# Three blocks of 512 columns for six of 256 in the second MLP of a fused linear-attention kernel

## Chip, cores and metric

One core of a Trainium2 chip. The metric is the device time of one execution in microseconds; the median of three runs stands for a kernel.

## The reference

A recurrent attention feeds two MLPs. With 1536 tokens and 384 features between the parts:

```python
x = attention(r, k, v, w, u)                 # 2 x 768 tokens, 8 heads of 48
xn = x / sqrt(mean(x*x) + 1e-6) * rms_g      # first MLP
x = (silu(xn @ w_gate) * (xn @ w_val)) @ w_out      # 384 -> 1536 -> 384
return ((x @ w_a) * (x @ w_b)) @ w_out2             # second MLP, same sizes
```

All inputs and outputs are float32.

## The kernel before

Everything stays on the chip between the parts, with the features on the 128 partitions and the tokens along the columns. The tokens are cut into NQ = 6 blocks of N = 256 columns. An item is one pass of one block through one MLP: items 0 to 5 are the first MLP, items 6 to 11 the second. Each item has NJ = 12 steps, one for each 128 of the 1536 hidden features. The attention of block n + 1 is worked off in pieces between the steps of item n (items 0 to 4), and the weights of the second MLP are loaded and split during item 5.

Each float32 operand of the MLPs is split into a high part, rounded to float32r, and a low part, the rest. A product is then three matmuls into the same PSUM bank (`three`, L839): high weights by high data, high by low, low by high. A step of item n has 27 matmuls, nine each for the gate product (`g_ps`), the value product (`v_ps`) and the down product (`o_ps`). Every matmul takes other weights, so every one has a weight load of 128 columns.

The order on each engine is written out by hand, and semaphores connect the engines. With i = 12 n + j, step i of the engines is:

- TensorE (L883): `up` into `g_ps`, `up` into `v_ps`, then `down` of step i - 1. Before the gate product it waits until `gated` of step i - 1 has been read out of `g_ps`, before the value product until `hid` of step i - 1 has read `v_ps`, and in `down` (L853) until `h_lo` is written; at j = 0 also for the split of `x` and for the copies of `o_ps`.
- ACT (L543): `gated` from `g_ps` (SiLU in the first MLP, a copy in the second), then `h_hi` from `hid`. At j = 0 and 1 it copies the finished `o_ps` into `x2` (L522), and at j = 8 to 10 it splits the high part of the next item's `x` (L515). In item 5 it also splits second-MLP weights (L420), the last three at j = 11.
- DVE (L685): `hid` = `v_ps` times `gated`, then `h_lo` = `hid` - `h_hi`; at j = 8 to 10 the low part of the next item's `x` (L676), and the low parts of weights.
- SP (L361 to L367): a store of each finished item of the second MLP; the last item goes in three stores, one for each `o_ps` bank.

`gated` and `hid` have two buffers of 256 columns, `h_hi` and `h_lo` three, `x_hi` and `x_lo` two (one for even, one for odd items). The PSUM banks hold 512 columns each, of which 256 are used. Items 7 to 10 run in a hardware loop of two rounds with two items each (`every_block`, L232); all other items are straight code.

Of the kernel before, what the change touches and what calls it, by code (L numbers as in the profile page):

```python
# [19 lines left out]
N = B * C  # L20
# [8 lines left out]
KD = DM // P  # L29
NJ = DFF // P  # L30
ITEMS = 2 * NQ
NH = 3
# [76 lines left out]
def build(nc, r_t, k_t, w_t, v_s, u_col, g_col, shape_consts, wts1, wts2, out):  # L109
    ctx = ExitStack()  # L110
    with ctx:
# [117 lines left out]
        def step_n(n, j):  # L229
            return n * NJ + j + 1  # L230

        def every_block(queue, step):  # L232


            for n in range(NQ + 1):
                for j in range(NJ):
                    step(n, j, 0)
            with queue.Fori(0, NQ - 3, 2) as ahead:
                for n in (NQ + 1, NQ + 2):
                    for j in range(NJ):  # L240
                        step(n, j, ahead)
            for j in range(NJ):
                step(ITEMS - 1, j, 0)

        def block_cols(q):
            return bass.ds(q * N, N)

# [43 lines left out]
        def _(sp):  # L291
# [69 lines left out]
            for q in range(NQ - 1):  # L361
                sp.wait_ge(o_copied, KD * (NQ + q + 1))
                sp.dma_start(out[:, q], x2[:, :, q * N:(q + 1) * N]).then_inc(stored, 16)
            for m in range(KD):
                sp.wait_ge(o_copied, KD * (ITEMS - 1) + m + 1)
                sp.dma_start(out[:, NQ - 1, m], x2[:, m, (NQ - 1) * N:NQ * N]).then_inc(stored, 16)
            sp.wait_ge(stored, 16 * (NQ - 1 + KD))  # L367

# [50 lines left out]
        def _(act):  # L419
# [94 lines left out]

            def split_x_hi(n, src, i, ahead=0):  # L515
                if n < NQ:
                    act.wait_ge(xn_done, KD * n + i + 1)
                if n >= 2 and i == 0:
                    act.wait_ge(val_done, step_n(n - 2 + ahead, NJ - 1))
                nc.scalar.activation(x_hi[:, n % 2, i], src[:, i], ACT.Copy).then_inc(xhi_done, 1)  # L520

            def copy_out(n, ms, ahead):  # L522

                if n < ITEMS - 1:
                    act.wait_ge(out_done, step_n(n + ahead, NJ - 1))
                if n == 0:
                    wait_split(act, NSTEPS - 1)
                cols = block_cols(n % NQ + ahead)
                for m in ms:
                    if n == ITEMS - 1:  # L530
                        act.wait_ge(last_out, m + 1)
                    nc.scalar.activation(x2[:, m, cols], o_ps[m][:, 0:N], ACT.Copy)\
                      .then_inc(o_copied, 1)
# [9 lines left out]
            def step(n, j, ahead):  # L543
                later = ahead * NJ
                i = n * NJ + j
                act.wait_ge(gate_done, i + 1 + later)
                if i >= 2:
                    act.wait_ge(hid_done, i - 1 + later)
                nc.scalar.activation(gated[:, i % 2], g_ps[:, 0:N], ACT.Silu if n < NQ else ACT.Copy)\  # L549
                  .then_inc(gated_done, 1)  # L550
                if n + 1 < NQ:
                    attention(n + 1, 3 * j)
                if n and j == 1:
                    copy_out(n - 1, range(1, KD), ahead)
                act.wait_ge(hid_done, i + 1 + later)
                if i >= NH:
                    act.wait_ge(out_done, i - NH + 1 + later)
                nc.scalar.activation(h_hi[:, i % NH], hid[:, i % 2], ACT.Copy).then_inc(hhi_done, 1)  # L558
                if n + 1 < NQ:
                    attention(n + 1, 3 * j + 1)  # L560
                    attention(n + 1, 3 * j + 2)
                if n and j == 0:
                    copy_out(n - 1, (0,), ahead)
                if NQ - 1 <= n < ITEMS - 1 and NJ - KD - 1 <= j < NJ - 1:
                    q = n + 1 - NQ
                    split_x_hi(n + 1, x2[:, :, block_cols(q + ahead)], j - NJ + KD + 1, ahead)
                for s in splits_at(i):
                    split_hi(s)

            every_block(act, step)  # L570
            copy_out(ITEMS - 1, range(KD), 0)


        @block.vector
        def _(dve):
# [99 lines left out]

            def split_x_lo(n, src, i, ahead=0):  # L676
                dve.wait_ge(xhi_done, KD * (n + ahead) + i + 1)
# [7 lines left out]
            def step(n, j, ahead):  # L685
                later = ahead * NJ
                i = n * NJ + j
                if n + 1 < NQ:
                    attention(n + 1, 3 * j)

                dve.wait_ge(gated_done, i + 1 + later)
                dve.wait_ge(val_done, i + 1 + later)
                if i >= 2:
                    dve.wait_ge(hhi_done, i - 1 + later)
                nc.vector.tensor_tensor(hid[:, i % 2], v_ps[:, 0:N], gated[:, i % 2], ALU.mult)\  # L695
# [3 lines left out]
                dve.wait_ge(hhi_done, i + 1 + later)  # L699
                nc.vector.tensor_tensor(h_lo[:, i % NH], hid[:, i % 2], h_hi[:, i % NH].bitcast(F32),  # L700
                                        ALU.subtract).then_inc(hlo_done, 1)
                if n + 1 < NQ:
                    attention(n + 1, 3 * j + 2)
                if NQ - 1 <= n < ITEMS - 1 and NJ - KD - 1 <= j < NJ - 1:
                    q = n + 1 - NQ
                    split_x_lo(n + 1, x2[:, :, block_cols(q + ahead)], j - NJ + KD + 1, ahead)
# [4 lines left out]
            every_block(dve, step)  # L711


        @block.tensor
        def _(pe):
# [128 lines left out]

            def up(n, j, mat, bank, ahead):
                for k in range(KD):
                    if j == 0 and mat == 0:
                        pe.wait_ge(xlo_done, KD * (n + ahead) + k + 1)
                    last = three(bank[:, 0:N], (slice(None), mat, j), slice(k * P, (k + 1) * P),
                                 x_hi[:, n % 2, k], x_lo[:, n % 2, k], k == 0, k == KD - 1)  # L850
                return last

            def down(i, ahead):  # L853
                n, j = divmod(i, NJ)
                pe.wait_ge(hlo_done, i + 1 + ahead * NJ)
                for m in range(KD):
                    if j == 0 and n:
                        pe.wait_ge(o_copied, KD * (n - 1 + ahead) + m + 1)
# [23 lines left out]

            def step(n, j, ahead):  # L883
                later = ahead * NJ
                i = n * NJ + j
                weights(n, j, "up")
                if i:
                    pe.wait_ge(gated_done, i + later)
                up(n, j, 0, g_ps, ahead).then_inc(gate_done, 1)
                if n + 1 < NQ:  # L890
                    attention(n + 1, 3 * j)
                if i:
                    pe.wait_ge(hid_done, i + later)
                up(n, j, 1, v_ps, ahead).then_inc(val_done, 1)
                if n + 1 < NQ:
                    attention(n + 1, 3 * j + 1)
                if i:
                    pn, pj = divmod(i - 1, NJ)
                    weights(pn, pj, "down")
                    down(i - 1, ahead)  # L900
                if n + 1 < NQ:
                    attention(n + 1, 3 * j + 2)

            every_block(pe, step)
            down(ITEMS * NJ - 1, 0)


# [54 lines left out]
```

## Time and profile before

| | |
|---|---|
| median of three runs | 614.79 us |
| all three | 614.79, 616.66, 613.46 us |
| the profiled execution: its own time | 617.28 us |
| the profiled execution: its span | 615.5 us |
| TensorE matmuls: busy | 585.8 us, 7136 instructions |
| DVE busy | 322.4 us |
| ACT busy | 262.6 us |
| mean granted TensorE clock | 0.963 |

The span runs from the first to the last instruction of the profiled execution; its own time is the device time of the same execution, 1.8 us more. Busy times are added up over the span; matmuls overlap one another in the records, and their ends are modelled, so that the distance between two starts says more than a duration. A granted clock of 1.00 is TensorE's full 2.4 GHz, 0.50 is 1.2 GHz.

### The profile page before, as it was taken

The numbers are of one execution on the slowest core, as the hardware profiler recorded it, in microseconds if no ns is written. First come the engines' busy times: TensorE is split into PE (matmuls) and PEld (weight loads), VectorE is DVE, ScalarE is ACT, GpSimd is POOL, SyncE is SP. The second block draws the span as 40 slices with busy tenths as digits, with TensorE's granted clock in tenths as the row PEclk, the third lists the DMA queues.
The fourth block names the chain that finished last, engine by engine and source line by source line (L and its number), as shares of the span: only waits on it lengthen the run. The fifth ranks groups of instructions, "written<-read, shape, count | busy, mean of one in ns | idle before, by whom it ended". The sixth has DMA issues, their size and how long they took to land.

```text
span 615.5 us, 16852 instructions
## 1 busy us (share of the span) xinstructions
PE 585.8 (95%) x7136; PEld 560.7 (91%) x7136; DVE 322.4 (52%) x692; ACT 262.6 (43%) x625; POOL 97.1 (16%) x137
## 2 busy tenths in 40 slices
PE   5588979899999999999999999999999999999997
PEld 5477879889998998899889999999999999999997
DVE  4949945794679269547945467332232322323222
ACT  3163485428434652753375456233232332323322
POOL 4614325143024104401410000000000000000000
PEclk8559979999999999999999999999999999999999
DMA  8125244011210201020001900000000000000000
GB/s 222 32 63 190 72 125 122 2 33 28 63 32 3 62 28 34 9 81 3 4 4 27 426 14 1 1 2 28 1 0 28 2 26 0 0 26 0 27 1 26
DMA packets 14723, 28.43 MB, mean 46 GB/s; under 512 B 1856, under 2 KB 9472, under 8 KB 13888
## 3 DMA queue, kind: packets, MB, share of 16 engines
q1 hardware_dynamic: 14256, 26.88, 13.7%
q8 instruction: 51, 0.84, 0.6%
q10 hardware_dynamic: 400, 0.58, 0.4%
q14 instruction: 16, 0.13, 0.1%
HBM read 24.51 MB, written 2.36 MB: 44 GB/s over the span
## 4 chain that ended last, share of the span: by engine, by line
PE 83%; DVE 7%; ACT 4%; issue 3%; DMA 2%; SPq 1%; DVEq 0%; ACTq 0%
PE v_ps L841 9%; PE o_ps L841 9%; PE g_ps L841 8%; PE v_ps L842 8%; PE v_ps L843 8%; PE g_ps L842 8%; PE g_ps L843 8%; PE o_ps L843 8%; PE o_ps L842 8%; DVE arena L604 3%; PE a_ps L757 2%; PE a_ps L776 2%; PE y_ps L811 1%; PE y_ps L807 1%; PE a_ps L765 1%
## 5 line engine op out<-in xcount | busy, mean ns | idle before, releaser
L695 DVE TENSOR_TENSOR hid<-v_ps,gated 128x256 f32<-128x256 f32 x144 | 61.1, 424 | 186.8 <-PE v_ps L843 150.9
L558 ACT ACTIVATE h_hi<-hid 128x256 fp32r<-128x256 f32 x144 | 60.1, 417 | 181.7 <-DVE hid L695 181.6
L841 PE MATMUL o_ps<-h_hi,w_hi 128*128 128x256 f32 x432 | 126.7, 293 | 3.5 <-DVE w_lo L280 2.7
L841 PE MATMUL g_ps<-x_hi,w_hi 128*128 128x256 f32 x432 | 126.3, 292 | 0.8 <-DVE w_lo L280 0.8
L841 PE MATMUL v_ps<-x_hi,w_hi 128*128 128x256 f32 x432 | 125.4, 290 | 0.4 <-DVE hid L695 0.4
L842 PE MATMUL g_ps<-x_lo,w_hi 128*128 128x256 f32 x432 | 122.5, 284 | 0.0
L843 PE MATMUL g_ps<-x_hi,w_lo 128*128 128x256 f32 x432 | 122.5, 283 | 0.0
L843 PE MATMUL o_ps<-h_hi,w_lo 128*128 128x256 f32 x432 | 122.4, 283 | 0.0
L842 PE MATMUL o_ps<-h_lo,w_hi 128*128 128x256 f32 x432 | 122.4, 283 | 0.0
L842 PE MATMUL v_ps<-x_lo,w_hi 128*128 128x256 f32 x432 | 122.1, 283 | 0.0
L843 PE MATMUL v_ps<-x_hi,w_lo 128*128 128x256 f32 x432 | 122.0, 282 | 0.0
L549 ACT ACTIVATE gated<-g_ps 128x256 f32<-128x256 f32 x144 | 55.1, 383 | 126.2 <-PE g_ps L843 125.8
L604 DVE TENSOR_TENSOR arena<-arena 48x256 f32<-48x256 f32 x164 | 89.0, 543 | 15.0 <-PE a_ps L736 11.8
L700 DVE TENSOR_TENSOR h_lo<-hid,h_hi 128x256 fp32r<-128x256 f32 x144 | 64.2, 446 | 53.8 <-ACT h_hi L558 52.9
L841 PEld LDWEIGHTS o_ps<-h_hi,w_hi 128*128 128x128 f32 x432 | 82.8, 192 | 7.2 <-DVE w_lo L280 3.0
L396 POOL TENSOR_TENSOR arena<-arena 112x256 f32<-112x256 f32 x84 | 65.6, 782 | 131.8 <-PE a_ps L736 69.8
L841 PEld LDWEIGHTS v_ps<-x_hi,w_hi 128*128 128x128 f32 x432 | 82.5, 191 | 3.5 <-issue 1.8
L841 PEld LDWEIGHTS g_ps<-x_hi,w_hi 128*128 128x128 f32 x432 | 83.0, 192 | 2.3 <-DVE w_lo L280 1.1
L842 PEld LDWEIGHTS g_ps<-x_lo,w_hi 128*128 128x128 f32 x432 | 83.2, 193 | 0.1
L843 PEld LDWEIGHTS g_ps<-x_hi,w_lo 128*128 128x128 f32 x432 | 83.1, 192 | 0.0
L842 PEld LDWEIGHTS o_ps<-h_lo,w_hi 128*128 128x128 f32 x432 | 83.1, 192 | 0.0
L843 PEld LDWEIGHTS o_ps<-h_hi,w_lo 128*128 128x128 f32 x432 | 83.0, 192 | 0.0
(68 smaller groups left out, 697.7 us busy)
## 6 DMA issues: line engine op xcount, KB each, us to landing
x<-wts SPq DMA_DIRECT2D x18, 384.0 KB, 5.0
arena<-wts SPq DMA_DIRECT2D x6, 1152.0 KB, 12.1
arena<-w_t SPq DMA_DIRECT2D x6, 448.0 KB, 3.9
arena<-r_t SPq DMA_DIRECT2D x12, 192.0 KB, 3.7
arena<-v_s SPq DMA_DIRECT2D x6, 384.0 KB, 3.5
arena<-k_t SPq DMA_DIRECT2D x5, 448.0 KB, 3.6
out<-x SPq DMA_DIRECT2D x5, 384.0 KB, 2.5
arena<-arena SPq DMA_DIRECT2D x36, 16.0 KB, 2.2
```

What stands on the lines that cost most here:

```text
L396: nc.gpsimd.tensor_tensor(e, e, totals(L, c, 1, slice(0, ROWS)), ALU.mult)\
L549: nc.scalar.activation(gated[:, i % 2], g_ps[:, 0:N], ACT.Silu if n < NQ else ACT.Copy)\
L558: nc.scalar.activation(h_hi[:, i % NH], hid[:, i % 2], ACT.Copy).then_inc(hhi_done, 1)
L604: last = nc.vector.tensor_tensor(o, o, totals(L, c, 0, rows), ALU.mult)
L695: nc.vector.tensor_tensor(hid[:, i % 2], v_ps[:, 0:N], gated[:, i % 2], ALU.mult)\
L700: nc.vector.tensor_tensor(h_lo[:, i % NH], hid[:, i % 2], h_hi[:, i % NH].bitcast(F32), ALU.subtract).then_inc(hlo_done, 1)
L757: last = nc.tensor.matmul(o.rearrange("p (h b l) -> p h b l", h=2, l=L), kk[:, g, s:s + T], odd_cols(rr[:, g, :, s:s + T], L), start=True, ...
L765: last = nc.tensor.matmul(o.rearrange("p (h l) -> p h l", h=2), kk[:, g, s:s + L], rr[:, g, :, s + L:s + 2 * L], start=True, stop=True)
L776: last = nc.tensor.matmul(a_ps[c][:, p * C:p * C + ROWS], kk[:, c * PAIRS + p, :], ident[0:ROWS, 0:ROWS], start=True, stop=True)
L841: nc.tensor.matmul(o, w_hi[w][:, f], hi, start=start, stop=False)
L842: nc.tensor.matmul(o, w_hi[w][:, f], lo, start=False, stop=False)
L843: return nc.tensor.matmul(o, w_lo[w][:, f], hi, start=False, stop=stop)
```

## The change

The second MLP becomes three items (6 to 8) of N2 = 512 columns; the first keeps its six of 256. The buffers stay as they are and are used whole: `gated`, `hid`, `x_hi` and `x_lo` with both halves as one, `h_hi` and `h_lo` with two of their three slots. So from item 6 on there is one buffer of each, and the waits follow: `gated` waits for the `hid` before it, `hid` for the `h_lo` before it, `h_hi` for the `down` before it. The split of the next `x` moves from j = 8 to 10 to j = 11, on ACT between `gated` and `h_hi`, on DVE between `hid` and `h_lo`, and waits for the last value product of the running item; for item 6 the first half is still split at j = 8 to 10 of item 5, the second half at j = 11. The hardware loop is gone, all nine items are straight code. The output has its features ahead of the tokens, and SP stores items 6 and 7 whole and item 8 in three stores.

```diff
+N2 = 2 * N
+ITEMS = NQ + NQ * N // N2
...
+        def every_block(step):
+            for n in range(ITEMS):
                 for j in range(NJ):
-                    step(n, j, 0)
-            with queue.Fori(0, NQ - 3, 2) as ahead:
-                for n in (NQ + 1, NQ + 2):
...
+                    step(n, j)
+        def width(n):
+            return N if n < NQ else N2
+        def xlo_n(n, k):
+            return KD * n + k + 1 + (KD if n >= NQ else 0)
+        def hid_at(i):
+            return hid[:, i % 2] if i < NQ * NJ else hid[:, :, :].rearrange("p b t -> p (b t)")
+        def h_at(h, i):
+            return h[:, i % NH] if i < NQ * NJ else h[:, :, :].rearrange("p b t -> p (b t)")[:, 0:N2]
+        def x_at(x, n, k):
+            return x[:, n % 2, k] if n < NQ else x[:, :, k]
...
+            def split_item_hi(n, i):
+                act.wait_ge(val_done, step_n(n - 1, NJ - 1))
+                if n == NQ:
+                    nc.scalar.activation(x_hi[:, 1, i], x2[:, i, N:2 * N], ACT.Copy).then_inc(xhi_done, 1)
+                else:
+                    src = x2[:, i, item_cols(n)].rearrange("p (b t) -> p b t", b=2)
+                    nc.scalar.activation(x_hi[:, :, i], src, ACT.Copy).then_inc(xhi_done, 1)
...
@@ ACT, step @@
-                if i >= 2:
-                    act.wait_ge(hid_done, i - 1 + later)
+                if i >= NQ * NJ:
+                    act.wait_ge(hid_done, i)
+                elif i >= 2:
+                    act.wait_ge(hid_done, i - 1)
...
+                if NQ - 1 <= n < ITEMS - 1 and j == NJ - 1:
+                    for k in range(KD):
+                        split_item_hi(n + 1, k)
+                act.wait_ge(hid_done, i + 1)
+                if i >= NQ * NJ:
+                    act.wait_ge(out_done, i)
+                elif i >= NH:
+                    act.wait_ge(out_done, i - NH + 1)
+                nc.scalar.activation(h_at(h_hi, i), hid_at(i), ACT.Copy).then_inc(hhi_done, 1)
...
@@ DVE, step @@
+                if i >= NQ * NJ:
+                    dve.wait_ge(hlo_done, i)
+                elif i >= 2:
+                    dve.wait_ge(hhi_done, i - 1)
...
+                if NQ - 1 <= n < ITEMS - 1 and j == NJ - 1:
+                    for k in range(KD):
+                        split_item_lo(n + 1, k)
...
@@ TensorE, up and down @@
-                        pe.wait_ge(xlo_done, KD * (n + ahead) + k + 1)
-                    last = three(bank[:, 0:N], (slice(None), mat, j), slice(k * P, (k + 1) * P),
-                                 x_hi[:, n % 2, k], x_lo[:, n % 2, k], k == 0, k == KD - 1)
+                        pe.wait_ge(xlo_done, xlo_n(n, k))
+                    last = three(bank[:, 0:width(n)], (slice(None), mat, j), slice(k * P, (k + 1) * P),
+                                 x_at(x_hi, n, k), x_at(x_lo, n, k), k == 0, k == KD - 1)
...
-                    last = three(o_ps[m][:, 0:N], (slice(None), 2, j), slice(m * P, (m + 1) * P),
-                                 h_hi[:, i % NH], h_lo[:, i % NH], j == 0, j == NJ - 1)
+                    last = three(o_ps[m][:, 0:width(n)], (slice(None), 2, j), slice(m * P, (m + 1) * P),
+                                 h_at(h_hi, i), h_at(h_lo, i), j == 0, j == NJ - 1)
```

## Rows read from the trace of the kernel before

**Rows 1.** Page: busy us, share and instructions; granted clock in 40 slices (tenths).

```profile
PE 585.8 (95%) x7136; PEld 560.7 (91%) x7136; DVE 322.4 (52%) x692; ACT 262.6 (43%) x625; POOL 97.1 (16%) x137
...
PEclk8559979999999999999999999999999999999999
```

**Rows 2.** Page: chain of work that ended last, shares of the span by engine.

```profile
PE 83%; DVE 7%; ACT 4%; issue 3%; DMA 2%; SPq 1%; DVEq 0%; ACTq 0%
```

**Rows 3.** Windows: busy us of each engine (instructions), clock, DMA share, GB/s.

```profile
core 0: us, PE busy (x) PEld busy (x) DVE busy (x) ACT busy (x) POOL busy (x), PEclk, DMA share, GB/s
...
85.50:92.00 6.50, 6.10 (x28) 5.88 (x30) 3.69 (x5) 4.74 (x11) 2.75 (x2) 0.50 0.77 224
...
377.45:610.70 233.25, 233.25 (x1946) 233.23 (x1944) 70.81 (x163) 70.56 (x182) 0.00 (x0) 1.00 0.03 9
```

**Rows 4.** Timeline, TensorE, second MLP: start us, duration us, engine, line, operation.

```profile
400.01 0.28 PE L843 MATMUL o_ps<-h_hi,w_lo 128*128 128x256 f32 x1
400.13 0.28 PE L841 MATMUL g_ps<-x_hi,w_hi 128*128 128x256 f32 x1
```

**Rows 5.** Timeline, TensorE, the stretch at half clock (two records left out).

```profile
87.14 0.41 PE L843 MATMUL o_ps<-h_hi,w_lo 128*128 128x256 f32 x1
...
87.78 0.41 PE L843 MATMUL o_ps<-h_hi,w_lo 128*128 128x256 f32 x1
```

**Rows 6.** Timeline, weight loads of one attention product at full clock, eight merged.

```profile
153.89 0.98 PEld L776 LDWEIGHTS a_ps<-consts,arena 112*128 112x128 f32 x8
```

**Rows 7.** Timeline and line view (minimum/median/maximum ns) around the mean-square matmul, L819.

```profile
L819 PE MATMUL y_ps<-arena,ones x12: 377/379/796, 41.2 to 325.4; 112*128 112x256 f32 x12
...
325.18 0.59 PE L819 MATMUL y_ps<-arena,ones 112*128 112x256 f32 x2
...
325.40 0.19 PEld L841 LDWEIGHTS g_ps<-x_hi,w_hi 128*128 128x128 f32 x1
325.61 0.19 PEld L842 LDWEIGHTS g_ps<-x_lo,w_hi 128*128 128x128 f32 x1
```

**Rows 8.** Groups by line, wide ACT and DVE passes: busy us, mean ns | idle.

```profile
L438 ACT ACTIVATE w_hi<-arena 128x768 fp32r<-128x768 f32 x18 | 14.4, 829 | 0.0
...
L494 ACT ACTIVATE arena<-y_ps 112x512 f32<-112x512 f32 x12 | 7.2, 600 | 0.0
...
L280 DVE TENSOR_TENSOR w_lo<-arena,w_hi 128x768 fp32r<-128x768 f32 x18 | 16.7, 956 | 3.6 <-ACT w_hi L438 3.6
```

**Rows 9.** Timeline of the end, TensorE, ACT and DVE; in brackets the idle before.

```profile
610.61 0.28 PE L843 MATMUL o_ps<-h_hi,w_lo 128*128 128x256 f32 x1
611.30 0.39 PE L841 MATMUL o_ps<-h_hi,w_hi 128*128 128x256 f32 x1 [0.41 <-DVE h_lo L700]
...
612.36 0.28 PE L843 MATMUL o_ps<-h_hi,w_lo 128*128 128x256 f32 x1
...
610.36 0.42 ACT L558 ACTIVATE h_hi<-hid 128x256 fp32r<-128x256 f32 x1 [1.21 <-DVE hid L695]
611.96 1.09 ACT L532 ACTIVATE x<-o_ps 128x256 f32<-128x256 f32 x3 [1.18 <-PE o_ps L843]
...
610.81 0.43 DVE L700 TENSOR_TENSOR h_lo<-hid,h_hi 128x256 fp32r<-128x256 f32 x1 [0.48 <-ACT h_hi L558]
```

**Rows 10.** Groups by line in the second MLP (377.4 to 612.7 us).

```profile
L695 DVE TENSOR_TENSOR hid<-v_ps,gated 128x256 f32<-128x256 f32 x72 | 30.6, 425 | 126.7 <-PE v_ps L843 122.0 <-ACT gated L549 4.7
...
L678 DVE TENSOR_TENSOR x_lo<-x,x_hi 128x256 fp32r<-128x256 f32 x15 | 6.4, 424 | 0.0
L520 ACT ACTIVATE x_hi<-x 128x256 fp32r x12 | 4.8, 402 | 0.0
```

**Rows 11.** Page: DMA issues, number, KB of each, median us from issue to landing.

```profile
out<-x SPq DMA_DIRECT2D x5, 384.0 KB, 2.5
...
out<-x SPq DMA_DIRECT2D x3, 128.0 KB, 1.8
```

**Rows 12.** Timeline, TensorE: the wait ahead of the stretch at half clock.

```profile
85.90 0.58 PE L841 MATMUL o_ps<-h_hi,w_hi 128*128 128x256 f32 x1 [2.74 <-DVE w_lo L280]
```

More of the change, by code:

```diff
@@ L30 @@
 NJ = DFF // P
-ITEMS = 2 * NQ
+N2 = 2 * N
+ITEMS = NQ + NQ * N // N2
 NH = 3
@@ L230, in step_n, with item_cols, gated_at @@
             return n * NJ + j + 1
-        def every_block(queue, step):
-            for n in range(NQ + 1):
+        def every_block(step):
+            for n in range(ITEMS):
                 for j in range(NJ):
-                    step(n, j, 0)
-            with queue.Fori(0, NQ - 3, 2) as ahead:
-                for n in (NQ + 1, NQ + 2):
[L240 to L246, printed above, removed]
+                    step(n, j)
+        def width(n):
+            return N if n < NQ else N2
+        def item_cols(n):
+            return slice(n * N, (n + 1) * N) if n < NQ else slice((n - NQ) * N2, (n - NQ + 1) * N2)
+        def xlo_n(n, k):
+            return KD * n + k + 1 + (KD if n >= NQ else 0)
+        def gated_at(i):
+            return gated[:, i % 2] if i < NQ * NJ else gated[:, :, :].rearrange("p b t -> p (b t)")
+        def hid_at(i):
[4 more added lines that the diff above has]
+            return x[:, n % 2, k] if n < NQ else x[:, :, k]
         def odd_cols(ap, L):
@@ L360, in _ @@
                   .then_inc(raw2_in[t], 16)
-            for q in range(NQ - 1):
-                sp.wait_ge(o_copied, KD * (NQ + q + 1))
-                sp.dma_start(out[:, q], x2[:, :, q * N:(q + 1) * N]).then_inc(stored, 16)
+            for n in range(NQ, ITEMS - 1):
+                sp.wait_ge(o_copied, KD * (n + 1))
+                sp.dma_start(out[:, :, item_cols(n)], x2[:, :, item_cols(n)]).then_inc(stored, 16)
             for m in range(KD):
                 sp.wait_ge(o_copied, KD * (ITEMS - 1) + m + 1)
-                sp.dma_start(out[:, NQ - 1, m], x2[:, m, (NQ - 1) * N:NQ * N]).then_inc(stored, 16)
-            sp.wait_ge(stored, 16 * (NQ - 1 + KD))
+                sp.dma_start(out[:, m, item_cols(ITEMS - 1)], x2[:, m, item_cols(ITEMS - 1)])\
+                  .then_inc(stored, 16)
+            sp.wait_ge(stored, 16 * (ITEMS - 1 - NQ + KD))
         @block.gpsimd
@@ L513, in with_bonus, with split_x_hi @@
                 last.then_inc(bonus_done, 1)
-            def split_x_hi(n, src, i, ahead=0):
+            def split_x_hi(n, src, i):
                 if n < NQ:
@@ L531, in copy_out @@
                         act.wait_ge(last_out, m + 1)
-                    nc.scalar.activation(x2[:, m, cols], o_ps[m][:, 0:N], ACT.Copy)\
+                    nc.scalar.activation(x2[:, m, item_cols(n)], o_ps[m][:, 0:width(n)], ACT.Copy)\
                       .then_inc(o_copied, 1)
@@ L542, in _, with step @@
                     split_hi(EARLY_HI.index(k))
-            def step(n, j, ahead):
-                later = ahead * NJ
+            def step(n, j):
                 i = n * NJ + j
-                act.wait_ge(gate_done, i + 1 + later)
-                if i >= 2:
-                    act.wait_ge(hid_done, i - 1 + later)
-                nc.scalar.activation(gated[:, i % 2], g_ps[:, 0:N], ACT.Silu if n < NQ else ACT.Copy)\
+                act.wait_ge(gate_done, i + 1)
+                if i >= NQ * NJ:
+                    act.wait_ge(hid_done, i)
+                elif i >= 2:
+                    act.wait_ge(hid_done, i - 1)
+                nc.scalar.activation(gated_at(i), g_ps[:, 0:width(n)], ACT.Silu if n < NQ else ACT.Copy)\
                   .then_inc(gated_done, 1)
@@ L553, in step @@
                 if n and j == 1:
[L554 to L558, printed above, removed]
+                    copy_out(n - 1, range(1, KD))
+                if NQ - 1 <= n < ITEMS - 1 and j == NJ - 1:
[7 more added lines that the diff above has]
+                nc.scalar.activation(h_at(h_hi, i), hid_at(i), ACT.Copy).then_inc(hhi_done, 1)
                 if n + 1 < NQ:
@@ L562, in step @@
                 if n and j == 0:
[L563 to L566, printed above, removed]
+                    copy_out(n - 1, (0,))
+                if n == NQ - 1 and NJ - KD - 1 <= j < NJ - 1:
+                    split_x_hi(NQ, x2[:, :, 0:N], j - NJ + KD + 1)
                 for s in splits_at(i):
                     split_hi(s)
-            every_block(act, step)
-            copy_out(ITEMS - 1, range(KD), 0)
+            every_block(step)
+            copy_out(ITEMS - 1, range(KD))
         @block.vector
@@ L674, in attention, with split_item_lo, split_x_lo @@
                     split_x_lo(q, xr, k - SPLIT_AT)
-            def split_x_lo(n, src, i, ahead=0):
-                dve.wait_ge(xhi_done, KD * (n + ahead) + i + 1)
+            def split_item_lo(n, i):
+                dve.wait_ge(xhi_done, xlo_n(n, i))
+                if n == NQ:
+                    nc.vector.tensor_tensor(x_lo[:, 1, i], x2[:, i, N:2 * N], x_hi[:, 1, i].bitcast(F32),
+                                            ALU.subtract).then_inc(xlo_done, 1)
+                else:
+                    src = x2[:, i, item_cols(n)].rearrange("p (b t) -> p b t", b=2)
+                    nc.vector.tensor_tensor(x_lo[:, :, i], src, x_hi[:, :, i].bitcast(F32), ALU.subtract)\
+                      .then_inc(xlo_done, 1)
+            def split_x_lo(n, src, i):
+                dve.wait_ge(xhi_done, KD * n + i + 1)
                 nc.vector.tensor_tensor(x_lo[:, n % 2, i], src[:, i], x_hi[:, n % 2, i].bitcast(F32),
@@ L684, in _, with step @@
                     split_lo(EARLY_LO.index(k))
-            def step(n, j, ahead):
-                later = ahead * NJ
+            def step(n, j):
                 i = n * NJ + j
@@ L689, in step @@
                     attention(n + 1, 3 * j)
[L691 to L695, printed above, removed]
+                dve.wait_ge(gated_done, i + 1)
+                dve.wait_ge(val_done, i + 1)
+                if i >= NQ * NJ:
+                    dve.wait_ge(hlo_done, i)
+                elif i >= 2:
+                    dve.wait_ge(hhi_done, i - 1)
+                nc.vector.tensor_tensor(hid_at(i), v_ps[:, 0:width(n)], gated_at(i), ALU.mult)\
                   .then_inc(hid_done, 1)
@@ L698, in step @@
                     attention(n + 1, 3 * j + 1)
-                dve.wait_ge(hhi_done, i + 1 + later)
-                nc.vector.tensor_tensor(h_lo[:, i % NH], hid[:, i % 2], h_hi[:, i % NH].bitcast(F32),
+                if NQ - 1 <= n < ITEMS - 1 and j == NJ - 1:
+                    for k in range(KD):
+                        split_item_lo(n + 1, k)
+                dve.wait_ge(hhi_done, i + 1)
+                nc.vector.tensor_tensor(h_at(h_lo, i), hid_at(i), h_at(h_hi, i).bitcast(F32),
                                         ALU.subtract).then_inc(hlo_done, 1)
@@ L703, in step @@
                     attention(n + 1, 3 * j + 2)
-                if NQ - 1 <= n < ITEMS - 1 and NJ - KD - 1 <= j < NJ - 1:
-                    q = n + 1 - NQ
-                    split_x_lo(n + 1, x2[:, :, block_cols(q + ahead)], j - NJ + KD + 1, ahead)
+                if n == NQ - 1 and NJ - KD - 1 <= j < NJ - 1:
+                    split_x_lo(NQ, x2[:, :, 0:N], j - NJ + KD + 1)
                 for s in splits_at(i):
@@ L709, in step @@
                         split_lo(s)
-            every_block(dve, step)
+            every_block(step)
         @block.tensor
@@ L881, in _, with step @@
             keep_warm(WARM_BETWEEN)
-            def step(n, j, ahead):
-                later = ahead * NJ
+            def step(n, j):
                 i = n * NJ + j
@@ L887, in step @@
                 if i:
-                    pe.wait_ge(gated_done, i + later)
-                up(n, j, 0, g_ps, ahead).then_inc(gate_done, 1)
+                    pe.wait_ge(gated_done, i)
+                up(n, j, 0, g_ps).then_inc(gate_done, 1)
                 if n + 1 < NQ:
@@ L892, in step @@
                 if i:
-                    pe.wait_ge(hid_done, i + later)
-                up(n, j, 1, v_ps, ahead).then_inc(val_done, 1)
+                    pe.wait_ge(hid_done, i)
+                up(n, j, 1, v_ps).then_inc(val_done, 1)
                 if n + 1 < NQ:
@@ L899, in step @@
                     weights(pn, pj, "down")
-                    down(i - 1, ahead)
+                    down(i - 1)
                 if n + 1 < NQ:
                     attention(n + 1, 3 * j + 2)
-            every_block(pe, step)
-            down(ITEMS * NJ - 1, 0)
+            every_block(step)
+            down(ITEMS * NJ - 1)
 def token_major(a):
@@ L955 @@
     aps = [nc.dram_tensor(n, a.shape, F32, kind="ExternalInput").ap() for n, a in arrays.items()]
-    out = nc.dram_tensor("out", [P, NQ, KD, N], F32, kind="ExternalOutput").ap()
+    out = nc.dram_tensor("out", [P, KD, NQ * N], F32, kind="ExternalOutput").ap()
     build(nc, *aps, out)
     res = run_bass_kernel_spmd(nc, [arrays], core_ids=[0]).results[0]["out"]
-    y = res.reshape(P, NQ, KD, B, C).transpose(3, 1, 4, 2, 0)
+    y = res.reshape(P, KD, NQ, B, C).transpose(3, 2, 4, 1, 0)
     return np.ascontiguousarray(y.reshape(B * S, DM))
```

15 lines of the change are left out of this document (7 added, 8 removed).

## The prediction

> **What bounds the kernel now.** I read the busy table and the 40 slices first: TensorE is busy 95% of the span, and from the middle of the run every slice is full at full clock [rows 1]. The chain of work that ended last agrees: 83% of it is TensorE [rows 2]. The change touches only the second MLP, so I then cut that stage out by windows. From 377.45 us, where its first gate matmul starts, to 610.70 us TensorE has no gap at all; DVE and ACT work 30% of that stretch, and the granted clock is 1.00, which is the 2.4 GHz level [rows 3]. The code puts 72 steps of 27 matmuls = 1944 there (two more records reach over the edges). So the stage lasts as long as TensorE's instruction stream, and only two things can move the end: the time from one matmul's start to the next's (the pitch), and waits that open a gap in the stream.
>
> The pitch is read from start times, because the ends of matmuls are modelled. It is 400.13 - 400.01 = 0.120 us for 256 columns [rows 4], and 1944 x 0.120 = 233.28 us is the whole stage, up to 610.73. The question is how 0.120 is made up. The same matmuls have also run at the clock's other level: in a stretch granted 0.50, that is 1.2 GHz [rows 3], three pitches take 87.78 - 87.14 = 0.64, so 0.2133 each [rows 5]. That is 256 columns at 1.2 GHz with nothing on top. Were 0.120 all column time, it would have doubled to 0.240; were a fixed 0.0133 added to every matmul, 0.227 would stand there. So the columns need 0.1067 at full clock, and the other 0.0133 appears only when a matmul is that short. The likely source is the weight load under it: loads of the same 128 columns, under matmuls that stream a little less, follow each other at (0.98 - 0.19) / 7 = 0.113 [rows 6], so 0.1067 is less than a load and its hand-over need.
>
> **The change, part by part.** *Wider matmuls.* 1944 matmuls of 256 columns become 972 of 512, with the same 128-column load each. Column time is 512 / 2.4 GHz = 0.2133, as long as in the half-clock rows, where the load was fully covered. No full-clock row has a 512-column float32r matmul. The nearest are plain float32 matmuls of 256 columns, whose records I take for two passes over them (an estimate: 379 ns a record against 0.28 us for one float32r pass): of two records, the first starts at 325.18, the load behind them at 325.40, and the next at 325.61 [rows 7]: 0.22 and 0.21 for 512 columns, a 128-column load under each. Bounds: 0.2133 (nothing added) and 0.2267 (the 0.0133 stays). I take 0.216, between the two nearest rows.
>
> The Trainium skill has another figure in "TensorE: Matmul & The Clock Gate", section "Back-to-back issue gap": a sustained 131 ns for each pair of weight load and 512-column matmul. By it the 972 matmuls would end 972 x 0.085 = 83 us earlier still; the rows 0.2133, 0.21 and 0.22 disagree, being columns divided by clock.
>
> The stage then goes: 9 matmuls of the last narrow block that fall into its first step, 9 x 0.120 = 1.08; and 963 of 512 columns up to the last wait, 963 x 0.216 = 208.01.
>
> *One buffer in place of two.* At 512 columns `gated`, `hid`, `x_hi` and `x_lo` have no second half, and `h_hi`/`h_lo` lose their three slots. First the durations. A 512-column ACT pass is 0.60 from PSUM [rows 8]; from SBUF it lies between 0.42 at 256 columns and 0.829 at 768, so 0.62; a DVE pass lies between 0.43 and 0.956, so 0.69 [rows 8, 9]. ACT starts 0.31 after the last matmul's start at 256 columns (last copy: 613.05 - 0.38 = 612.67, against 612.36 [rows 9]), so 0.42 at 512.
>
> Inside a step, `h_hi` now waits until the `down` before has read the old one, and behind it on ACT stands the next `gated`. From the last `down` matmul's start: 0.42, `h_hi` 0.62, hand-over 0.03, `h_lo` 0.69, hand-over 0.06 = 1.82, which is 1.61 after TensorE has moved on. But TensorE moves on to 18 matmuls of the next gate and value products, 3.89 us. The wait is covered with 2.28 to spare; `gated` is not due on ACT before 1.94 + 0.20, when `h_hi` is long done, and the two late copies of `o_ps`, queued behind that `gated`, are ready 1.62 and 2.22 after the gate's last matmul starts and due at 2.81 and 3.46. `hid` now waits for the `h_lo` before it, but that stands ahead of it on DVE anyway, and `gated` for the `hid` before it, some three microseconds old by then. Cost: nothing; uncovered, the wait would cost 1.61 in each step (a rival, below).
>
> At the two seams between wide blocks the split of the next `x` can only start when the last value product is read. Cover: 9 `down` matmuls, so TensorE comes 2.16 after that product's last start. ACT 0.42 + 0.62; DVE is held by `hid` till about 1.15, then 0.69 and 0.06: ready at 1.90, 0.26 to spare; parts two and three come 0.69 apart, against 0.65 for TensorE's use, and still fit. At the seam into the stage the second half has 256 columns and the cover is 9 x 0.120: ready at 0.38 + 0.42 + 0.42 + 0.06 = 1.28 from `hid` or `x_hi`, then `x_lo` [rows 10], TensorE there at 1.20. I charge 0.10 (0 to 0.5). Three weight splits queued behind it on ACT and DVE slip by 0.4; their first reader is ten steps away.
>
> *The end.* Here nothing stands between the last two `down`s. Now TensorE goes idle from 610.73 to 611.30, 0.57 [rows 9]; after, it is the 1.61 from above: +1.04. The last copy is +0.22 (0.60 for 0.38) and its release +0.11. The last stores carry 256 KB instead of 128: between 1.8 for 128 KB and 2.5 for 384 KB [rows 11] lies +0.35 for one, and with three close together up to 0.7; I take 0.5.
>
> *The rest.* The loop becomes straight code: nine blocks are laid out instead of ten, and the old loop's turns left no gap in the stage [rows 3], so neither a gain nor a loss. Fewer ACT and DVE instructions, and SP's two earlier stores of 768 KB where five of 384 KB stood, lie beside TensorE and are worth nothing.
>
> **The sum**, in the profiled execution: 377.45 + 0.10 + 1.08 + 208.01 = 586.64, + 1.61 idle = 588.25; the last matmul starts at 588.25 + 0.10 (start after idle, as now) + 8 x 0.216 = 590.08 instead of 612.36. Behind it stand 615.5 - 612.36 = 3.14 now, 3.14 + 0.11 + 0.22 + 0.5 = 3.97 then: 594.05, which is 21.45 less. That execution took 617.28, 2.5 more than the median of 614.79; taken off the median, it leaves 593.3.
>
> **The rivals.** *A fixed cost per matmul* (7%). The 0.0133 belongs to every matmul and merely was hidden at half clock. Pitch 0.2267, 972 x 0.0107 = 10.4 more: 603.7. For it: no such matmul is in the trace; against it: 0.21 and 0.22 at full clock.
>
> *The change doesn't do what it says* (2%). The moving operand `x` is now two pieces of 256 columns; if each piece pays like a matmul, or the float32r stream really runs at 0.120 per 256, the pitch is 0.240 and only the new waits remain: 593.3 + 972 x 0.024 = 616.6, the same as now. The half-clock rows speak against it.
>
> *The single buffer gets into the stream* (3%), the one that ends slower. It decides where the chain `down` to `h_hi` to `h_lo` to `down`, 1.61, outgrows the 3.89 of cover; at 3.89 + 21.45 / 36 = 4.49 the gain is gone, and if an order of waits that I overlooked took the cover away, 35 steps would show 1.61 each: 593.3 + 56.4 = 649.7. Against it: ACT and DVE work 30% of the stage now, and the code has both products between.
>
> The Trainium skill's page "Trainium Kernel Development and Optimization", section "Best Practices", says that consistent bubbles can mean that SBUF or PSUM ran out. By that rule this rival would look like a gap of one length in each step; the trace of before has none.
>
> *The clock falls in the longer idle at the end* (3%). It fell once, in a stretch whose wait was 2.74 [rows 3, 12]; at 0.50 the last 9 matmuls cost 9 x 0.21 = 1.9 more: 595.2.
>
> *The page's 131 ns* (1%): 593.3 - 82.6 = 510.7.
>
> **How the numbers follow.** The forecast has 84%. Its own spread: pitch 0.2133 gives -2.6 and 0.220 gives +3.9; the runs before spread from -1.3 to +1.9 about their median. That makes 589.4 to 599, which takes in the clock rival; what is left out is 13% of rivals and a few per cent of the forecast. A difference of 0.5% is about what a measurement of this kernel can tell from none; on the faster side of it lie the forecast, the fixed cost, the clock and the page, 95%; within it 2%; beyond on the slower side 3%.
>
> **What would show it.** Right: 512-column matmuls 0.215 to 0.218 apart from 377.5 on, loads hidden, no gap until about 586.6, then one of 1.6 before the last nine, and a last matmul near 590. A pitch of 0.227 shows the fixed cost, 0.240 that nothing was won; a gap in every step, ended by `h_lo`, shows the single buffer; a gap at the seams ended by `x_lo` shows that I mis-sized the splits. The forecast hangs on one price that no full-clock row has, the 512-column float32r matmul.

## The result and the profile after

| | before | after |
|---|---|---|
| median | 615.55 us (4 runs) | 606.23 us (4 runs, 605.95 to 606.87) |
| ratio, 95% interval | | 0.9854 [0.9824, 0.9884] |
| the profiled execution: its own time, span | 617.28, 615.5 | 606.24, 604.4 |
| TensorE matmuls: busy, instructions | 585.8, 7136 | 571.1, 6164 |

The change is faster by 1.5%, on the side that was forecast, but it wins 9.3 us where 21.5 were forecast, and 606.23 lies outside the range of 589.4 to 599.

The first two rows are windows of the changed kernel, with the columns of [rows 3]. The others are its TensorE timeline: two starts in mid-stage, which answer to [rows 4], and the seam where the 512-column stage begins.

```profile
377.78:597.28 219.50, 219.50 (x973) 181.71 (x972) 57.28 (x84) 53.90 (x92) 0.00 (x0) 1.00 0.02 8
597.28:604.40 7.12, 2.52 (x10) 1.61 (x9) 0.69 (x1) 2.42 (x4) 0.00 (x0) 1.00 0.30 110
...
399.17 0.39 PE L885 MATMUL v_ps<-x_hi,w_lo 128*128 128x512 f32 x1
399.40 0.39 PE L883 MATMUL o_ps<-h_hi,w_hi 128*128 128x512 f32 x1
...
377.52 0.28 PE L885 MATMUL o_ps<-h_hi,w_lo 128*128 128x256 f32 x1
377.78 0.47 PE L883 MATMUL g_ps<-x_hi,w_hi 128*128 128x512 f32 x1
```

TensorE still has no gap in the stage: 219.50 of 219.50 us busy, at full clock. So everything hangs on the pitch, and that is 0.23 in the rows, over the whole stage (219.50 - 1.08) / 963 = 0.2268. It was forecast at 0.216, with 0.2267 as the upper bound: the stage lasts as long as the rival "a fixed cost per matmul" has it.

The end, answering to [rows 9] (same columns, with the DVE and ACT rows behind TensorE's), the waits of ACT, DVE and TensorE between 340 and 605 us (total, times, longest), and the stores, answering to [rows 11]:

```profile
597.05 0.39 PE L885 MATMUL o_ps<-h_hi,w_lo 128*128 128x512 f32 x1
598.95 0.50 PE L883 MATMUL o_ps<-h_hi,w_hi 128*128 128x512 f32 x1 [1.50 <-DVE h_lo L743]
...
600.90 0.40 PE L885 MATMUL o_ps<-h_hi,w_lo 128*128 128x512 f32 x1
...
597.54 0.63 ACT L587 ACTIVATE h_hi<-hid 128x512 fp32r<-128x512 f32 x1 [3.54 <-PE o_ps L885]
599.95 1.99 ACT L555 ACTIVATE x<-o_ps 128x512 f32<-128x512 f32 x3 [1.78 <-PE o_ps L885]
...
598.20 0.69 DVE L743 TENSOR_TENSOR h_lo<-hid,h_hi 128x512 fp32r<-128x512 f32 x1 [2.01 <-ACT h_hi L587]
```

```profile
ACT h_hi L587 <- PE o_ps L885: 117.8, 36, 3.5
...
PE o_ps L883 <- DVE h_lo L743: 1.5, 1, 1.5
```

```profile
out<-x SPq DMA_DIRECT2D x3, 256.0 KB, 2.0
```

The single buffer is plain to see: `h_hi` waits for the `down` before it in all 36 steps, up to 3.5 us each. But TensorE waits for `h_lo` once only, at the end, for 598.95 - 597.05 - 0.227 = 1.67.

### The profile page after: what moved, and what is told of

Its sections match the earlier page's. It is cut to its first block, busy times and chain, and to the rows that moved or that the text cites. A ratio compares the mean times of both kernels' runs of the same rounds, so it can differ in the third digit from the quotient of the medians.

```text
span 604.4 us, 14398 instructions
## 1 busy us (share of the span) xinstructions
PE 571.1 (94%) x6164; PEld 507.3 (84%) x6164; DVE 310.5 (51%) x614; ACT 247.9 (41%) x538; POOL 97.5 (16%) x137
## 4 chain that ended last, share of the span: by engine, by line
PE 83%; DVE 8%; ACT 4%; issue 3%; DMA 2%; SPq 0%; DVEq 0%; ACTq 0%
PE v_ps L883 9%; PE o_ps L883 9%; PE g_ps L883 8%; PE v_ps L885 8%; PE v_ps L884 8%; PE g_ps L884 8%; PE g_ps L885 8%; PE o_ps L885 8%; PE o_ps L884 8%; DVE arena L632 3%; PE a_ps L799 2%; PE a_ps L818 2%; PE y_ps L853 1%; PE y_ps L849 1%; PE a_ps L807 1%
## 5 line engine op out<-in xcount | busy, mean ns | idle before, releaser
L883 PE MATMUL o_ps<-h_hi,w_hi 128*128 128x256 f32 (+1 forms) x324 | 107.1, 331 | 4.6 <-DVE w_lo L294 2.7
L883 PE MATMUL g_ps<-x_hi,w_hi 128*128 128x256 f32 (+1 forms) x324 | 107.5, 332 | 1.2 <-DVE w_lo L294 0.9
L883 PE MATMUL v_ps<-x_hi,w_hi 128*128 128x256 f32 (+1 forms) x324 | 106.8, 330 | 0.4 <-DVE hid L735 0.4
L884 PE MATMUL g_ps<-x_lo,w_hi 128*128 128x256 f32 (+1 forms) x324 | 103.4, 319 | 0.0
L884 PE MATMUL v_ps<-x_lo,w_hi 128*128 128x256 f32 (+1 forms) x324 | 103.4, 319 | 0.0
L885 PE MATMUL v_ps<-x_hi,w_lo 128*128 128x256 f32 (+1 forms) x324 | 103.4, 319 | 0.0
L885 PE MATMUL g_ps<-x_hi,w_lo 128*128 128x256 f32 (+1 forms) x324 | 103.4, 319 | 0.0
L885 PE MATMUL o_ps<-h_hi,w_lo 128*128 128x256 f32 (+1 forms) x324 | 103.0, 318 | 0.0
L884 PE MATMUL o_ps<-h_lo,w_hi 128*128 128x256 f32 (+1 forms) x324 | 102.9, 318 | 0.0
L884 PEld LDWEIGHTS v_ps<-x_lo,w_hi 128*128 128x128 f32 x324 | 62.0, 191 | 4.2
```

Of the source, the lines that this page charges most:

```text
L883: nc.tensor.matmul(o, w_hi[w][:, f], hi, start=start, stop=False)
L884: nc.tensor.matmul(o, w_hi[w][:, f], lo, start=False, stop=False)
L885: return nc.tensor.matmul(o, w_lo[w][:, f], hi, start=False, stop=stop)
```

## The experiments

### What the 512-column matmul costs by itself

> The changed kernel, and behind its last matmul series of 20 further matmuls whose results go nowhere (so its time is not to be compared), each series on a line of its own, with ACT and DVE quiet; then four short series after waits long enough that the clock should have fallen. The pitch (start to start) in each is the result. Theory A, a fixed cost of 0.0133 us in each float32r matmul at full clock that comes with loading 128 new weight columns: 0.2267 at 512 columns, 0.173 at 384, 0.120 at 256; with 64 or 32 weight columns it shrinks (0.220, 0.217). Theory B, the two pieces of 256 columns in which x is read: contiguous 512 columns take 0.2133 to 0.216, the two-piece series 0.2267. Theory C, matmuls that add onto the same PSUM bank one behind the other: series that start anew each, or go round three banks, take 0.2133 to 0.216. Theory D, float32r itself: plain float32 over 512 columns pays at most 0.005 for two passes (0.427 to 0.432), and bfloat16 about 0.216. Theory E, ACT and DVE working beside it: all quiet series at 512 columns take 0.2133 to 0.216. At half clock: 0.4267 at 512 and 0.2133 at 256 by all; at 128 columns 0.213 if the load takes two array cycles for each weight column, 0.107 if it is as quick as the columns.

The edit, behind the last `down` of the changed kernel (shortened; `w_at(k)` takes other weights each time, `flat` is one stretch of columns of `w_lo`, `halves` a bfloat16 tile):

```diff
             down(ITEMS * NJ - 1)
+            probe(lambda k, s: mm(a_ps[0][:, 0:512], w_at(k), flat[:, 0:512], **s))
+            probe(lambda k, s: mm(a_ps[0][:, 0:384], w_at(k), flat[:, 0:384], **s))
...
+            probe(lambda k, s: mm(a_ps[0][0:32, 0:512], w_at(k, P, 32), flat[:, 0:512], **s))
...
+            probe(lambda k, s: mm(a_ps[0][:, 0:512], w_at(k).bitcast(F32), flat[:, 0:512].bitcast(F32), **s))
...
+            probe(lambda k, s: mm(a_ps[0][:, 0:512], halves[:, 8 * k:8 * k + P], halves[:, 0:512], **s))
```

TensorE's timeline, one row for each series (start, stretch, line, operands, weight rows * weight columns, rows x columns, number):

```profile
601.53 4.71 PE L977 MATMUL a_ps<-w_lo,w_hi 128*128 128x512 f32 x20
606.07 3.65 PE L978 MATMUL a_ps<-w_lo,w_hi 128*128 128x384 f32 x20
609.56 2.55 PE L979 MATMUL a_ps<-w_lo,w_hi 128*128 128x256 f32 x20
611.95 2.35 PE L980 MATMUL a_ps<-w_lo,w_hi 128*128 128x128 f32 x20
614.14 4.79 PE L981 MATMUL a_ps<-x_hi,w_hi 128*128 128x512 f32 x20
618.76 4.77 PE L982 MATMUL a_ps<-w_lo,w_hi 128*64 128x512 f32 x20
623.38 4.81 PE L983 MATMUL a_ps<-w_lo,w_hi 128*32 128x512 f32 x20
628.02 4.73 PE L984 MATMUL a_ps<-w_lo,w_hi 128*128 128x512 f32 x20
632.59 4.70 PE L985 MATMUL a_ps<-w_lo,w_hi 128*128 128x512 f32 x20
637.12 0.62 PE L986 MATMUL a_ps<-w_lo,w_hi 128*128 128x512 f32 x2
...
641.21 0.61 PE L986 MATMUL a_ps<-w_lo,w_hi 128*128 128x512 f32 x2
641.75 4.85 PE L987 MATMUL a_ps<-w_lo,w_hi 64*128 64x512 f32 x20
646.53 17.43 PE L988 MATMUL a_ps<-w_lo,w_hi 128*128 128x512 f32 x40
663.80 8.80 PE L989 MATMUL a_ps<-w_lo,w_hi 128*128 128x256 f32 x40
672.43 4.48 PE L990 MATMUL a_ps<-arena 128*128 128x512 bf16 x20
676.75 2.35 PE L991 MATMUL a_ps<-arena 128*128 128x256 bf16 x20
678.93 4.48 PE L992 MATMUL a_ps<-arena 128*128 128x512 bf16 x20
```

The window over the series (columns of [rows 3]) and the weight loads of two of them (busy us, mean ns | idle):

```profile
602.00:680.00 78.00, 78.00 (x344) 54.38 (x343) 0.00 (x0) 0.33 (x1) 0.00 (x0) 1.00 0.03 10
...
L988 PEld LDWEIGHTS a_ps<-w_lo,w_hi 128*128 128x128 f32 x40 | 7.5, 190 | 9.4 <-issue 9.4
L983 PEld LDWEIGHTS a_ps<-w_lo,w_hi 128*32 128x32 f32 x20 | 2.2, 109 | 2.5
```

The distance from one series' start to the next, by their number, is the pitch; the change from one series to the next is in it. Float32r: 0.227 at 512 columns, 0.1745 at 384, 0.1195 at 256. Once a series is under way, its starts are 0.2267, 0.1733 and 0.1200 apart, that is the columns at 2.4 GHz and 0.0133 more each time. At 128 columns it is 0.1095, not 0.067: there something else rules. The load of 128 weight columns fits (the plain float32 matmuls of [rows 6], with as large a load, come at 0.113), but no series had both few columns and few weight columns, so that this is argued and not shown.

All the other float32r series at 512 columns stay at 0.226 to 0.239: two pieces (0.231), 64 and 32 weight columns (0.231, 0.232), the same weights again and again (0.2285), no adding up (0.2265), three banks in turn ((641.21 - 637.12) / 18 = 0.227), half the rows (0.239). Those with 128 weight columns all come to 0.2267 once they are under way; with 64 and 32 it stays at 0.230 to 0.232. None is at 0.216, so theories B, C and E fall. A falls as far as the load is to blame: with a quarter of the weight columns a load lasts 0.109 in place of 0.188, and nothing is saved. Plain float32 (L988, L989) leaves two records for each matmul, 0.432 and 0.216 apart (0.429 and 0.216 once under way), so two passes over 512 and two over 256 columns pay about 0.003 together, under loads as long as float32r's; bfloat16 has 0.216 and 0.109. That is theory D: the 0.0133 belongs to float32r.

TensorE had been idle for 12 us before each of the last series, and they ran at a granted 0.50. The window over the one with 128 columns, and its row and the last one:

```profile
726.40:730.50 4.10, 4.03 (x19) 4.03 (x20) 0.02 (x1) 0.00 (x0) 0.00 (x0) 0.50 0.00 0
...
726.47 4.53 PE L995 MATMUL a_ps<-w_lo,w_hi 128*128 128x128 f32 x20 [11.97 <-DVE arena L761]
742.97 3.62 PE L996 MATMUL a_ps<-w_lo,w_hi 128*32 128x512 f32 x8 [11.97 <-DVE arena L761]
```

Here 512 columns take (3.62 - 0.63) / 7 = 0.427, just the columns at 1.2 GHz: the fixed cost is gone at this clock. And 128 columns take about 0.21, as long as 256 do in [rows 5]; a load of 128 weight columns that itself lasts 0.213 at half clock would explain it, and is again argued only.

### The second buffer of h

> The changed kernel with two buffers of 512 columns for h_hi and h_lo in place of one (nothing else). If the single buffer costs only the idle stretch ahead of the last down product, that stretch goes from 1.67 us (597.28 to 598.95) to about 0.35 and the span by 1.3, 0.2%; the pitch of the 512-column matmuls stays at 0.2267. If the single buffer also slows the steady steps, more than 1.3 is won; if the stretch is ruled by something else, nothing.

```diff
-        h_hi = sb("h_hi", [P, NH, N], F32R)
-        h_lo = sb("h_lo", [P, NH, N], F32R)
+        h_hi = sb("h_hi", [P, 4, N], F32R)
+        h_lo = sb("h_lo", [P, 4, N], F32R)
...
-                    act.wait_ge(out_done, i)
+                    act.wait_ge(out_done, max(i - 1, NQ * NJ))
```

604.19 us (601.24 to 605.94), 0.9816 [0.9766, 0.9865] against the kernel before. The end on TensorE:

```profile
595.53 0.39 PE L886 MATMUL o_ps<-h_hi,w_lo 128*128 128x512 f32 x1
596.11 0.50 PE L884 MATMUL o_ps<-h_hi,w_hi 128*128 128x512 f32 x1 [0.19 <-DVE h_lo L744]
```

The idle stretch is 596.11 - 595.53 - 0.227 = 0.35 instead of 1.67. The single buffer cost 1.3 us at the end and nothing elsewhere in the stage: its first 512-column matmul starts at 376.25 in this execution, so the stage up to the stretch lasts 219.5, as with one buffer. The rest of the 2.8 us in the profiled span lies ahead of the stage. The median is 2.0 below that of one buffer, 606.23, but the intervals of the two ratios overlap: what shows the 1.3 is the trace.

### Float32r or not, in the kernel itself

> The kernel before (256 columns, loop) with the high and low parts of x, h and the weights kept in bfloat16 in place of float32r, so that less of each low part is kept. If float32r is what costs 0.0133 us a matmul at full clock and bfloat16 costs 0.0025, as the series of the first experiment had it, the pitch goes from 0.120 to 0.109, the second MLP from 233.3 to 212, and with the 1944 matmuls of the first MLP about 42 us are won in all (about 573). If the cost belongs to short matmuls or to the load in this kernel, the pitch stays at 0.120.

> The changed kernel (512 columns) with the parts in bfloat16 in the same way. Pitch 0.216 in the second MLP, 210 us for it in place of 220.4; with 21 from the first MLP about 574.7. The telling comparison is with the 256-column kernel in bfloat16: if the whole gain of the change is half of the matmuls' fixed float32r cost, then with 0.0025 in its place widening wins only 972 x 0.0025 = 2.4 us and loses about 1.7 at the end and the seam, so the two are within 0.5% of each other. If the change wins in some other way, it wins its 9 to 11 us here too.

> The changed kernel with two buffers of h and the parts in bfloat16: 1.3 us less than with one buffer, so about 573.4, the fastest of all if both effects add.

The edit, the same in all three:

```diff
-        w_hi = sb("w_hi", [P, 3, NJ, DM], F32R)
+        w_hi = sb("w_hi", [P, 3, NJ, DM], BF16)
...
-                nc.vector.tensor_tensor(x_lo[:, n % 2, i], src[:, i], x_hi[:, n % 2, i].bitcast(F32),
+                nc.vector.tensor_tensor(x_lo[:, n % 2, i], src[:, i], x_hi[:, n % 2, i],
```

| parts in bfloat16 | median us | ratio to the kernel before |
|---|---|---|
| 256 columns, loop | 579.54 (578.91 to 581.45) | 0.9405 [0.9377, 0.9433] |
| 512 columns, one h | 578.87 (578.26 to 580.55) | 0.9383 [0.9362, 0.9404] |
| 512 columns, two h | 578.59 (577.90 to 579.83) | 0.9388 [0.9363, 0.9413] |

TensorE in mid-stage, nine pitches at 256 columns, then six at 512 (the records between are left out):

```profile
449.73 0.27 PE L842 MATMUL g_ps<-x_hi,w_hi 128*128 128x256 bf16 x1
...
450.71 0.27 PE L842 MATMUL v_ps<-x_hi,w_hi 128*128 128x256 bf16 x1
```

```profile
449.64 0.38 PE L885 MATMUL g_ps<-x_lo,w_hi 128*128 128x512 bf16 x1
...
450.94 0.38 PE L885 MATMUL g_ps<-x_lo,w_hi 128*128 128x512 bf16 x1
```

0.109 and 0.217: with bfloat16 the same narrow matmuls cost 0.011 less each, and widening then wins 0.7 us, 0.1%, less than can be told from nothing. The bfloat16 loads are shorter too (0.10 against 0.19), but in the first experiment a shorter load alone saved nothing. So the gain of the change is float32r's fixed cost, paid half as often, and nothing else of that size.

The bfloat16 kernels came out 4 to 7 us above what was expected. One part of it is the seam into the 512-column stage, here in the kernel with one h:

```profile
361.79 0.27 PE L886 MATMUL o_ps<-h_hi,w_lo 128*128 128x256 bf16 x1
362.98 0.38 PE L884 MATMUL g_ps<-x_hi,w_hi 128*128 128x512 bf16 x1 [0.92 <-DVE x_lo L709]
```

With a cover of 9 x 0.109 instead of 9 x 0.120 and all else shorter too, the split of `x` now shows, 0.92. And the stage starts at 362.98 instead of 377.78: what lies ahead of it got shorter by 14.8 us, not by 21. TensorE has other work there, and part of what the matmuls saved became waiting: from 200 to 300 us it is busy for 97.63 us, where it was 100.00 in the kernel before. A second buffer of h shortens the stretch at the end from 573.47 - 571.59 - 0.216 = 1.66 to 570.89 - 570.23 - 0.216 = 0.44, but moves the median by 0.3 only, within the spread of the runs. These kernels are the fastest by far, but they keep less of each low part: another arithmetic, not only another schedule. Of those that keep float32r, the one with two buffers of h has the lowest median, by less than the runs can tell.

### The loop written out

> The kernel before with its hardware loop written out as straight code and nothing else: the unrolling part of the change alone. No difference (pitch 0.120 throughout, same span within its spread), since the loop's turns leave no gap in the stage; if instruction fetch of the longer program got into the way, gaps ended by issue would show in the second MLP and it would be slower.

```diff
-            with queue.Fori(0, NQ - 3, 2) as ahead:
-                for n in (NQ + 1, NQ + 2):
-                    for j in range(NJ):
-                        step(n, j, ahead)
+            for n in range(NQ + 1, ITEMS - 1):
+                for j in range(NJ):
+                    step(n, j, 0)
```

616.30 us, ratio 0.9992 [0.9973, 1.001]. Its second MLP is as full as in [rows 3]:

```profile
377.61:609.81 232.20, 232.20 (x1937) 232.15 (x1935) 69.15 (x162) 69.67 (x180) 0.00 (x0) 1.00 0.03 10
```

Unrolling is no part of the gain.

### Float32r in turns with other kinds

> The changed kernel with other series of 30 further matmuls behind its last one (results unused, its time not to be compared). Two series take turns between a float32r matmul and another kind over the same 512 columns. If float32r's extra time stands behind its own columns, the distance from a float32r start to the next start is 0.227 and from the other kind's start to the next float32r start 0.216 (two passes of plain float32: as measured before); if it stands ahead of them (a slower hand-over into float32r), it is the other way round; if it comes only between two float32r matmuls, both are 0.216. Sizes: columns / 2.4 GHz + 0.0133 gives 0.200 at 448 and 0.147 at 320 columns; at 192 it would give 0.093, but there the load of 128 columns, seen at 0.110, should rule. A series with 64 weight columns, which had come out at 0.225 to 0.236, is there in float32r and in bfloat16 for a second look: 0.227 and 0.216 if the earlier spread was chance.

```diff
+            def turns(k, other):
+                if k % 2:
+                    return mm(a_ps[1][:, 0:512], *other(k), **each)
+                return mm(a_ps[0][:, 0:512], w_at(k), wide, **each)
```

TensorE and, behind it, one of its weight loads, where float32r (L970) and bfloat16 (L969) take turns; then two rows, ten pairs apart, where float32r and plain float32 (L969, two records a matmul) do; then the other series (of L974 without its first matmul):

```profile
600.80 0.39 PE L969 MATMUL a_ps<-arena 128*128 128x512 bf16 x1
600.84 0.58 PE L970 MATMUL a_ps<-w_lo,w_hi 128*128 128x512 f32 x1
601.26 0.39 PE L969 MATMUL a_ps<-arena 128*128 128x512 bf16 x1
...
601.26 0.10 PEld L969 LDWEIGHTS a_ps<-arena 128*128 128x128 bf16 x1 [0.26 <-issue]
...
612.10 1.02 PE L969 MATMUL a_ps<-w_lo,w_hi 128*128 128x512 f32 x2
...
622.96 1.02 PE L969 MATMUL a_ps<-w_lo,w_hi 128*128 128x512 f32 x2
...
624.02 6.03 PE L974 MATMUL a_ps<-w_lo,w_hi 128*128 128x448 f32 x29
629.89 4.56 PE L975 MATMUL a_ps<-w_lo,w_hi 128*128 128x320 f32 x30
634.29 3.49 PE L976 MATMUL a_ps<-w_lo,w_hi 128*128 128x192 f32 x30
637.62 7.01 PE L977 MATMUL a_ps<-w_lo,w_hi 128*128 128x512 f32 x30
644.47 7.07 PE L978 MATMUL a_ps<-w_lo,w_hi 128*64 128x512 f32 x30
651.47 6.66 PE L979 MATMUL a_ps<-arena 128*64 128x512 bf16 x30
658.06 7.09 PE L980 MATMUL a_ps<-w_lo,w_hi 128*128 128x512 f32 x30
```

Whether the 0.0133 stands ahead of the columns or behind them, this one did not decide. With bfloat16 a pair takes 601.26 - 600.80 = 0.46, more than 0.227 + 0.216, and the bfloat16 load no longer runs ahead: this change of kind costs another 0.02, and starts no longer tell when columns begin to flow. With plain float32 a pair takes (622.96 - 612.10) / 10 = 1.086, and 2 x 0.429 + 0.227 = 1.085: this change of kind costs nothing, and the 0.0133 is still paid, which speaks against a cost that comes only between two float32r matmuls.

The sizes confirm the law at 320 columns, 0.147. At 448 it is (629.89 - 624.02) / 29 = 0.2024, which is 0.0024 above the 0.200 of the law; why, stays open. At 192 it is 0.111, as at 128. With 64 weight columns float32r came out at 0.233 again (0.230 once under way), bfloat16 at 0.220 (its first distance still waits for the series ahead; 0.216 behind that). So the higher pitch with few weight columns was no chance.

## Why the prediction was wrong

The frame was right: TensorE's stream sets the time of the stage, and nothing else gets into it. What failed is the reading that the other 0.0133 "appears only when a matmul is that short", and with it one term of the sum, the step "I take 0.216, between the two nearest rows". The 0.0133 is there at 512 columns as at 256: the pitch measured 0.2268, and 972 x 0.0107 = 10.4 us of the gain went with it. With 0.2267 the prediction's own sum gives 21.45 - 10.4 = 11.05 us less than the profiled execution; the two profiled executions differ by 617.28 - 606.24 = 11.04. That this agrees to 0.01 is luck: TensorE was ready for the stage 0.19 later than in the sum (377.52 + 0.12 = 377.64, against 377.45), and its end took 0.47 less than was charged.

- **The nearest rows were of another kind.** [rows 7] are plain float32 matmuls. By the first experiment that kind pays about 0.003 a record, float32r 0.0133. The rows looked near because they had the columns, the load and the clock of the matmul in question; what they did not share, the number format, was what counted.
- **The half-clock rows could not tell.** From [rows 5] I took that nothing is added to the columns. That holds at half clock for 512 columns too (0.427), and still 0.0133 is there at full clock. I read a cost that depends on the clock as one that a longer matmul would cover. Besides, 128 columns take as long at that clock, so that 0.2133 may have been a load's time as well as the columns': the row fitted two readings.
- **The load as the source.** Argued from [rows 6], and wrong as the source of the 0.0133: loads of 32 columns do not lower it. Below 256 columns the load may rule (0.1095 at 128, 0.111 at 192), but no series with fewer weight columns was run there.
- **The chance of the rival.** "A fixed cost per matmul" had 7%. The only full-clock evidence against it were the plain float32 rows; as an estimate that any dearer kind could upset, it deserved far more, and its 603.7 belonged in the range.
- **The base.** The other 2.5 us: I took the difference off the median of 614.79, from a profiled execution of 617.28. With a fourth run the median is 615.55, so 0.8 of it is a base that was low; the other 1.7 is how far the profiled execution lay above that median, while the changed kernel's lay at its own. Later medians of the kernel before, 615.5 to 616.4, lie between the two. That 603.7 plus 2.5 makes the 606.2 measured is to this extent chance.

The smaller steps held, all but the end:

| step | predicted | measured |
|---|---|---|
| ACT 512 columns from SBUF, DVE 512 columns | 0.62, 0.69 | 0.63, 0.69 |
| seam into the stage | 0.10 | 377.78 - 377.52 - 0.12 = 0.14 |
| seams between wide blocks, waits inside steps | 0 | 0 |
| idle ahead of the last `down` | 1.61 | 1.67 |
| from the last matmul's start to the end | 3.97 | 604.4 - 600.90 = 3.50 |
| clock falls in that idle | no (3%) | no, 1.00 granted |
| loop | 0 | 0 (0.9992) |

The end was dearer in the forecast because the stores were. From the last copy's end to the span's end it is 604.4 - (599.95 + 1.99) = 2.46, and before the change it was 615.5 - (611.96 + 1.09) = 2.45 [rows 9], so the 0.5 charged for larger stores was not needed, though 256 KB landed in 2.0 us and 128 KB in 1.8.

The clock rival rested on a misreading, too: the clock had not fallen once but stood at 0.5 in the second and third slice as well [rows 1]. Nothing hung on it here.

What the Trainium skill's page "TensorE: Matmul & The Clock Gate", section "Back-to-back issue gap", gives for a sustained pair, 131 ns, no run here shows. The same section's other figure, columns divided by 2.4 and 2.5 ns on top, which it gives for a single matmul by itself, agrees in these streams with bfloat16 (0.216, 0.109) and not with float32r (0.227).

## What to carry to other kernels

Price a matmul from rows of its own number format; here a row of another format was only a lower bound, and the range had to reach to the other one. When a matmul's pitch is above columns divided by clock, find out by a short series of several widths whether the rest is fixed, before a forecast rests on it: here 256, 384 and 512 columns told it in 60 matmuls. And where a fixed cost per instruction is the aim, ask whether it can be removed rather than halved: the kind of operand gave four times what the width gave (36.9 us against 9.3, though in both MLPs, and with less of each low part kept).

## What was unexpected of the hardware

- A float32r matmul at full clock takes its columns and 0.0133 us, at 256, 320, 384 and 512 columns alike, in the kernel and in series with new or repeated weights, one bank or three; 0.0157 at 448, and 0.017 to 0.019 at 512 with 64 or 32 weight columns. At half clock it takes its columns alone (0.2133 at 256, 0.427 at 512). Plain float32, for two passes, and bfloat16 pay about 0.0025. Why, and whether the 0.0133 stands ahead of the columns or behind them, stays open.
- Float32r matmuls of 128 columns with 128 weight columns are no closer than 0.11 at full and 0.213 at half clock, as if the load ruled.
- Taking turns with bfloat16 costs float32r some 0.02 us a pair beyond both pitches; taking turns with plain float32 costs nothing.
- An idle stretch of 1.67 us on TensorE left the granted clock at 1.00.
